# The first row gather after the expert stage: what it waits for, where its rows land, and where the output weights are split

### What is the reference?

```python
# 1. causal attention with a decay bias: 4 x 8 heads, 576 positions, head size 64
x = attention(q, k, v, s)                      # 2304 rows x 512
# 2. mixture of experts: 8 experts, two per row, hidden size 1024
logits = x @ w_gate + log1p(exp(x @ w_noise)) * noise
top2   = two largest logits; weights = softmax over the two
x      = sum over the two experts: weight * (relu(x @ w1[e]) @ w2[e])
# 3. a gated layer, hidden size 1536
out = (sigmoid(x @ w_gate) * (x @ w_val)) @ w_out
```

### Which lines change?

- `LAST_PARTS` goes from 4 to 2. The last block's `hsTh` is copied by ScalarE in two halves (`last_turned`), without the copy to `hsT`; VectorE subtracts each half from PSUM (PC) into `hsTl`, in place of GpSimd. This comes ahead of `mix_rows(0)` in VectorE's list.
- Group 0's gather waits for `h_made` = 43 (the last block's first-layer products), reads from `blocks_upto` how many blocks are in use, and waits for the stores of that many.
- The buffers of slot 1 are laid out anew: `y1`, `y2` and `gvh` over the high first-layer weights, `x2h`, `x2l` and `gvl` over the low first-layer weights, the high output weights in two tensors `WOh_a` and `WOh_b` over the second-layer weights; `gv` moves out of the slot.
- ScalarE's 12 copies of the output weights move behind group 0's `high_half`; VectorE's 12 subtractions all move behind `low_half` (`WO_FIRST` is gone).
- TensorE runs `keep_busy(4)` in place of `keep_busy(40)` ahead of the first `turn_rows`.
- SP issues one new transfer behind the loads of expert 1: 896 rows of `f_out` (the input `w_out`) from memory to memory, to the rows 4608 to 5503 of `y_d`, which are the places of blocks 36 to 42. ScalarE waits for it (`y_filled`) ahead of its loop over the blocks.

```diff
-LAST_PARTS = 4
-WO_FIRST = 6
+LAST_PARTS = 2
+WOA = 8
...
+        w1h = Places(nc, slot1)
+        y1 = [w1h(f"y1_{i}", [P, DM], F32) for i in range(GT)]
+        y2 = [w1h(f"y2_{i}", [P, DM], F32) for i in range(GT)]
...
             load_expert(1, 1, parts)
+            sp.dma_start(y_d[2 * N:BLOCKS * P, :], f_out[0:BLOCKS * P - 2 * N, :]).then_inc(y_filled, 16)
             sp.wait_ge(tab_ready, 1)
...
             rows_low(BLOCKS - 1)
             hidden_low(BLOCKS - 2)
-            hidden_low(BLOCKS - 1, LAST_PARTS)
...
-                    pool.wait_ge(y_stored, 16 * BLOCKS + 1)
+                    pool.wait_ge(h_made, BLOCKS)
+                    blocks_used = pool.value_load(blocks_upto[0:1, E - 1:E], min_val=1, max_val=BLOCKS)
+                    pool.wait_ge(y_stored, 16 * blocks_used + 1)
...
+            def last_turned():
+                act.wait_ge(h_turned, BLOCKS)
+                for n in range(LAST_PARTS):
+                    cols = slice(F // LAST_PARTS * n, F // LAST_PARTS * (n + 1))
                     nc.scalar.activation(hsTh[:, cols], PC[:, cols], ACT.Copy).then_inc(hT_copied, 1)
-                    nc.scalar.activation(hsT[:, cols], PC[:, cols], ACT.Copy).then_inc(hT_copied, 1)
...
             block_turned(0)
+            act.wait_ge(y_filled, 16)
             with act.Fori(1, BLOCKS - 1) as i_:
...
-            block_turned(BLOCKS - 1, LAST_PARTS)
+            last_turned()
             block_out(BLOCKS - 1)
-            act.wait_ge(wo_loaded, 48)
-            act.wait_ge(y_made, BLOCKS + 1)
-            for f in range(F2C):
-                nc.scalar.activation(WOh[:, f, :], wo_raw(f), ACT.Copy).then_inc(wo_hi, 1)
...
             for i in range(GT):
                 high_half(0, 0, i)
+            act.wait_ge(wo_loaded, 48)
+            act.wait_ge(y_made, BLOCKS + 1)
+            for f in range(F2C):
+                nc.scalar.activation(wo_high(f), wo_raw(f), ACT.Copy).then_inc(wo_hi, 1)
             groups(act, group)
...
-            output_low(range(WO_FIRST))
+            for n_ in range(LAST_PARTS):
+                cols = slice(F // LAST_PARTS * n_, F // LAST_PARTS * (n_ + 1))
+                dve.wait_ge(hT_copied, 2 * (BLOCKS - 1) + n_ + 1)
+                nc.vector.tensor_tensor(hsTl[:, cols], PC[:, cols], hsTh[:, cols].bitcast(F32), ALU.subtract
+                                        ).then_inc(hTl_done, 1)
             mix_rows(0)
             for i in range(GT):
                 low_half(0, 0, i)
-            output_low(range(WO_FIRST, F2C))
+            output_low(range(F2C))
             groups(dve, group)
...
-            keep_busy(BUSY[3])
+            keep_busy(BUSY[4])
             for i in range(GT):
                 turn_rows(0, i)
                 keep_busy(BUSY[4])
```

More of the change, by code:

```diff
@@ L257, in program @@
         raw_o_a = Places(nc, wo_at)("raw_o_a", [P, F2C - WOB, DM], F32)
[L259 to L270, removed]
+        slot1 = slots_at + slot_size
+        w1_size, w2_size = 4 * W1C, 4 * W2C
+        w1h = Places(nc, slot1)
+        y1 = [w1h(f"y1_{i}", [P, DM], F32) for i in range(GT)]
+        y2 = [w1h(f"y2_{i}", [P, DM], F32) for i in range(GT)]
+        gvh = [w1h(f"gvh{i}", [P, GN], F32R) for i in range(2)]
+        assert w1h.at <= slot1 + w1_size
+        w2h = Places(nc, slot1 + w1_size)
+        WOh_a = w2h("WOh_a", [P, WOA, DM], F32R)
+        assert w2h.at <= slot1 + slot_size // 2
+        w1l = Places(nc, slot1 + slot_size // 2)
+        x2h = [w1l("x2h0", [P, DC, GN], F32R)]
+        x2l = [w1l("x2l0", [P, DC, GN], F32R)]
+        gvl = [w1l(f"gvl{i}", [P, GN], F32R) for i in range(2)]
+        assert w1l.at <= slot1 + slot_size // 2 + w1_size
+        w2l = Places(nc, slot1 + slot_size // 2 + w1_size)
+        WOh_b = w2l("WOh_b", [P, F2C - WOA, DM], F32R)
+        fin = [w2l(f"fin{i}", [P, DM], F32) for i in range(GT)]
+        sig = w2l("sig", [P, GN], F32)
+        assert w2l.at <= free_at, (w2l.at, free_at)
         y = Places(nc, n_.at)
@@ L274, in program @@
         x2l.append(y("x2l1", [P, DC, GN], F32R))
-        assert y.at <= end, (y.at, end)
+        gv = Places(nc, g.at)("gv", [P, GN], F32)
+        assert max(y.at, g.at + 4 * GN) <= end, (y.at, g.at, end)
         def turning(g, i):
@@ L287, in groups, with wo_high @@
             group(GROUPS - 1, 1)
+        def wo_high(f):
+            return WOh_a[:, f, :] if f < WOA else WOh_b[:, f - WOA, :]
         def wo_low(f):
@@ L370, in program @@
         y_made = sem("y_made")
+        y_filled = sem("y_filled")
         y_copied = sem("y_copied")
@@ L560, in _ @@
                                  ).then_inc(fin_stored, 16)
+            sp.wait_ge(y_stored, 16 * BLOCKS + 1)
             sp.wait_ge(fin_stored, 16 * NT)
@@ L676, in rows_low, with hidden_low @@
                                         ).then_inc(xsl_done, 1)
[L678 to L685, removed]
+            def hidden_low(i):
+                pool.wait_ge(hT_copied, 2 * i + 2)
+                pool.sem_inc(pool_passed, 1)
+                nc.gpsimd.tensor_tensor(hsTl[:, :], hsT[:, :], hsTh[:, :].bitcast(F32), ALU.subtract
+                                        ).then_inc(hTl_done, 1)
             gather(0)
@@ L833, in block_hidden, with block_turned @@
                 nc.scalar.activation(hs[:, :], PB[:, :], ACT.Relu).then_inc(h_copied, 1)
-            def block_turned(i, parts=1):
+            def block_turned(i):
                 act.wait_ge(h_turned, i + 1)
-                for n in range(parts):
-                    cols = slice(F // parts * n, F // parts * (n + 1))
+                nc.scalar.activation(hsTh[:, :], PC[:, :], ACT.Copy).then_inc(hT_copied, 1)
+                nc.scalar.activation(hsT[:, :], PC[:, :], ACT.Copy).then_inc(hT_copied, 1)
+            def last_turned():
+                act.wait_ge(h_turned, BLOCKS)
+                for n in range(LAST_PARTS):
+                    cols = slice(F // LAST_PARTS * n, F // LAST_PARTS * (n + 1))
                     nc.scalar.activation(hsTh[:, cols], PC[:, cols], ACT.Copy).then_inc(hT_copied, 1)
-                    nc.scalar.activation(hsT[:, cols], PC[:, cols], ACT.Copy).then_inc(hT_copied, 1)
             def block_out(i):
@@ L1473, in multiply @@
                     last = three(outs[i], gvh[f % 2][:, P * i:P * i + P], gvl[f % 2][:, P * i:P * i + P],
-                                 WOh[:, f, :], wo_low(f), f == 0, f == F2C - 1)
+                                 wo_high(f), wo_low(f), f == 0, f == F2C - 1)
                 last.then_inc(multiplied, 1)
```

3 lines of the change are left out of this document (2 added, 1 removed).

### Where does the old version spend its time?

One profiled execution on the slowest core, in us unless ns is written; L12 is line 12 of the kernel. 1 busy time (PEld: TensorE's weight loads), 2 busy tenths in 40 slices (PEclk: granted clock), 3 DMA queues, 4 the chain that ended last, 5 costly groups with the idle time before them and its releaser, 6 DMA issues.

```text
span 1365.9 us, 23168 instructions
## 1 busy us (share of the span) xinstructions
PE 1278.0 (94%) x7510; PEld 1104.4 (81%) x7511; DVE 473.2 (35%) x806; ACT 491.5 (36%) x973; POOL 370.8 (27%) x367
## 2 busy tenths in 40 slices
PE   6999999837999999999999999899999998999998
PEld 5777777636887777878787888789999988999997
DVE  6777777693012111121303052133222221312211
ACT  5788886312333323333333333321212121121211
POOL 3222221344334444443445354321010010100000
PEclk8999999958999999999999999999999999999999
DMA  4232334331141465141515131121011010100000
GB/s 98 54 70 62 69 73 146 132 115 26 46 136 63 142 220 191 46 161 38 161 38 169 44 125 46 50 67 47 24 27 44 1 48 24 47 24 0 24 0 24
DMA packets 100306, 99.82 MB, mean 73 GB/s; under 512 B 70113, under 2 KB 70113, under 8 KB 100257
## 3 DMA queue, kind: packets, MB, share of 16 engines
q1 hardware_dynamic: 84096, 62.28, 15.5%
q0 software_dynamic: 7344, 20.87, 5.4%
q10 hardware_dynamic: 8816, 15.99, 3.2%
HBM read 78.22 MB, written 20.89 MB: 73 GB/s over the span
## 4 chain that ended last, share of the span: by engine, by line
PE 86%; DVE 5%; POOL 3%; issue 3%; ACT 2%; DMA 1%; ACTq 0%; DVEq 0%; POOLq 0%
PE PB L1367 9%; PE PB L1369 9%; PE PB L1368 9%; PE PD L1367 8%; PE PD L1369 8%; PE PD L1368 8%; PE PD L1310 4%; PE PA L1367 4%; PE PA L1369 4%; PE PA L1368 4%; PE PB L1291 4%; PE PC L1261 3%; POOL hsTl L684 3%; PE PC L1402 2%; PE PB L1293 2%
## 5 line engine op out<-in xcount | busy, mean ns | idle before, releaser
L684 POOL TENSOR_TENSOR hsTl<-hsT,hsTh 128x1024 fp32r<-128x1024 f32 (+1 forms) x46 | 124.6, 2711 | 176.8 <-ACT hsT L840 176.8
L1367 PE MATMUL PD<-WX,hsTh 128*128 x344 | 140.0, 407 | 18.1 <-POOL hsTl L684 18.1
L1117 DVE CAST WX<-raw 128x4096 fp32r<-128x4096 f32 x14 | 32.1, 2293 | 346.5 <-DMA raw<-in_moe_w 346.5
L1160 DVE TENSOR_TENSOR gv<-sig,PB 128x384 f32<-128x384 f32 x72 | 39.9, 554 | 308.6 <-PE PB L1369 304.0
L1367 PE MATMUL PB<-WX,xsTh 128*128 x344 | 137.6, 400 | 3.0 <-POOL xsTl L675 3.0
L1369 PE MATMUL PD<-WX,hsTl 128*128 x344 | 136.1, 396 | 0.0
L1368 PE MATMUL PD<-WX,hsTh 128*128 x344 | 136.0, 395 | 0.0
L1369 PE MATMUL PB<-WX,xsTl 128*128 x344 | 134.3, 391 | 0.0
L1368 PE MATMUL PB<-WX,xsTh 128*128 x344 | 134.1, 390 | 0.0
L747 ACT ACTIVATE prob<-scores,nmax 128x128 f32<-128x128 f32 (+4 forms) x160 | 96.0, 600 | 42.6 <-DVE nmax L960 40.7
L882 ACT ACTIVATE sig<-PA 128x384 f32<-128x384 f32 x72 | 35.4, 492 | 195.9 <-PE PA L1369 195.9
(11 more groups left out here) (218 smaller groups left out, 2717.6 us busy)
## 6 DMA issues: line engine op xcount, KB each, us to landing
raw<-in_moe_w SPq DMA_DIRECT2D x32, 1024.0 KB, 5.3
y_d<-ys ACTq DMA_DIRECT2D x43, 256.0 KB, 2.3
out<-fin SPq DMA_DIRECT2D x18, 256.0 KB, 2.1
qin<-in_q SPq DMA_DIRECT2D x32, 128.0 KB, 2.4
kin<-in_k SPq DMA_DIRECT2D x32, 128.0 KB, 2.4
vin<-in_v SPq DMA_DIRECT2D x32, 128.0 KB, 2.4
x_d<-xtok ACTq DMA_DIRECT2D x16, 256.0 KB, 2.0
raw_g<-in_moe_w_gate SPq DMA_DIRECT2D x4, 768.0 KB
```

The lines of the kernel that those rows point to most:

```text
L684: nc.gpsimd.tensor_tensor(hsTl[:, cols], hsT[:, cols], hsTh[:, cols].bitcast(F32), ALU.subtract).then_inc(hTl_done, 1)
L1160: nc.vector.tensor_tensor(gv[:, :], sig[:, :], PB[:, 512 * (f % 2):512 * (f % 2) + GN], ALU.mult).then_inc(gv_done, 1)
L1367: pe.matmul(acc, hi, w_hi, start=first, stop=False)
```

### What were the times without the change?

| what | us |
|---|---|
| median of 3 runs | 1366.41 |
| lowest and highest | 1362.87 and 1371.95 |
| span of the profiled execution | 1365.9 |
| TensorE busy in it | 1278.0 |
| expert stage, first row turned to last block's products | 315.85 to 876.31 |
| TensorE from the last block to the first gate product | 876.31 to 895.25 |

### Did it help?

Run time went down by 1.2%.

| | median | runs | span of the profiled execution |
|---|---|---|---|
| before | 1367.56 us | 4, 1362.87 to 1371.95 | 1365.9 us |
| changed | 1354.16 us | 4, 1352.21 to 1354.95 | 1353.3 us, own time 1354.95 |

The ratio is 0.9882 (95% interval 0.9854 to 0.9910), which is 16 us faster (12.3 to 20.0); the two medians of four runs differ by 13.4. Forecast were 12.9. That the time came out only 0.7 us from the forecast is in part luck: in three later comparisons, 57 runs, the kernel before had medians of 1368.2 to 1370.4, 1.7 to 4.0 us above the 1366.4 that the forecast started from, and this makes up for a gain that the sum didn't have.

A forecast was written before the change was run, and what follows sets the result against it. Bound where the stages meet: TensorE idles or runs filler for 18.9 us. First output product 12.85 us earlier (903.84 to 891.0), nothing else: 1366.4 - 12.9 = 1353.5 us; own range 1350 to 1357, 8 in 10 1348 to 1359.

The forecast's parts named there:

- The passage: From the last block's end to the first product with output weights, which was forecast 12.85 us earlier, at 891.0.
- The gather's wait: Group 0's gather on GpSimd would wait only for block 42's first-layer product (862.3), with first emission at 864.0.
- the gate: TensorE's first gate product of group 0, where the two stages meet; forecast at 881.8, 13.4 us earlier.
- the new wait: TensorE would wait 0.6 us before the first output product, since the output weights are now split later.
- The low part's chain: ScalarE's copy and VectorE's subtraction ahead of the last block's low products; TensorE would start these 0.4 us earlier.
- The new transfer: SP's 1.8 MB memory-to-memory transfer: 4.3 to 9 us, up to twice that, landing by 309, at no cost.
- nothing before it and nothing behind: In the sum: the only gain is 12.85 us at the first output product, none earlier or later in the kernel.
- from there on the stage runs as before: Gated stage: later chunks have a lag of one chunk again, and its remaining course is unchanged.
- Rival 1: Output weights hold the gated stage up longer, a chain 1.1 us longer: 1354.6; counted inside the forecast's 86%.
- Rival 2: Between block and gate, TensorE's clock falls (1357.5, chance 3%) or the gather is late (up to 1355.5, 5%).
- Rival 3: All 43 blocks count as in use, so the gather starts at 881.5 as before: 1366, chance 2%.
- Rival 4: The new transfer runs on one engine, 69 us, and holds the expert stage: 1376 or 1397, chance 4%.

The follow-up runs named there:

- wait_all: Changed kernel, but group 0's gather waits for the stores of all 43 blocks, as before the change; ratio to the kernel before 0.9976.
- old_split: Changed kernel with ScalarE's 12 output-weight copies ahead of `high_half` and 6 of VectorE's 12 subtractions ahead of the mixing; ratio to before 0.9931.
- gp_low: Changed kernel with the last block's low half on GpSimd again, in four parts, ahead of the gather; ratio to before 0.9929.
- busy40: Changed kernel with `keep_busy(40)` (80 filler instructions) ahead of the first turn in place of 4; ratio to before 0.9969.
- head_pad: Changed kernel with 72 filler instructions more at the program's start; one run, pause 5.6 us, 462.5 us from first output product to end.
- head_cut: Changed kernel with 32 filler instructions fewer, at the program's start and in the first block; ratio to before 0.9870.
- fill_only: Kernel before with only the new memory-to-memory transfer and ScalarE's wait for it added; ratio to before 0.9992.
- busy0: Changed kernel without the 32 filler instructions ahead of and between the first turns (`BUSY[4]` 0 in place of 4); ratio to before 0.9845.
- tail_fill: Changed kernel, output weights split earlier, filler around first turns removed, 20 filler instructions behind them, 20 fewer at program start; 1347.56 us, ratio to before 0.9834.

### Why was the prediction right, and where it was not?

**The passage was right step by step.** The gather's wait (counted blocks over before it begins, first-layer products of block 42 the last to come): emission 1.8 us behind them, 1.7 forecast; the third mix 10.8 us later, 10.3 forecast. From the last block's end to the gate 5.66 us, 5.9 forecast; the new wait 0.43, 0.6 forecast; to the first output product 14.7, 15.1 forecast. wait_all, old_split, gp_low and busy40 took the four parts back one by one, and the passage grew to 27.5, 21.8, 22.0 and 22.7 us. So the whole gain needs all four: the early gather, the new order, the low half's move and the shorter filler. Without the first nothing is left of it in the passage, without one of the others less than half.

**Small misses.** The forecast took the first output product of before from the chain at 903.84; the timeline has it at 903.68. So gate and value of two chunks take 8.4 us and not 8.6, the new wait should have come out at 0.8, and the gain at 12.7. The low part's chain gained 0.2 us (3.10 from the turning's start to the first product before, 2.91 now), not 0.4, since VectorE's end was followed by TensorE after 0.34 us, not the 0.14 taken from another place. The new transfer took 7.4 us, nearer the 9 from the whole loads than the 4.3 from the busiest slice. The first block was to be turned at 315.9 as before; it was turned at 317.5 in the first trace and at 315.0 in the second. The clock wasn't at 1.00 all the way from 876 to 900 as forecast: the stretch at 1.2 GHz in the last block reached past 876 in the first trace.

**What failed is in the sum: "nothing before it and nothing behind", and "from there on the stage runs as before".** Behind the passage 3.7 us went as well, not quite a third of the 12.9 that were sized. The forecast took the 72 filler instructions for dead weight in the passage alone. They also push the group loop back in TensorE's list, and the pause at the loop's jump back depends on its place: 5.0 to 5.6 us in the four builds with 72 more instructions ahead of the loop, 1.7 to 2.2 in the five builds with as many as the changed kernel, itself among them, none in four with 32 fewer. head_pad and head_cut moved it with filler elsewhere, so it isn't the filler's time or clock.

The queue of instruction fetches shows the difference between a pause and none: nine or ten packets more from the jump back on, or not one before the loop's end is near. Where the clock falls behind it, the pause costs more than its length. A short pause cost 1.9 and 2.1 us in all in the two traces in which the clock stayed at 1.00 (old_split, wait_all, against the 454.5 without pause) and 3.4 to 4.0 in the four in which 3.4 us at 1.2 GHz followed; the long one cost 6.9 to 8.0, 7.7 in the kernel before. So the place in the list settles the pause, and of the 3.7 us that were gained here 3.2 or 3.3 are its length; the rest hangs on the clock behind it.

The Trainium skill ("Runtime: NRT & Kernel Launch", instruction fetch mechanics) says that instructions come in blocks of 16 KB, 256 instructions, and that TensorE holds 128 KB of them. The 16 KB packets agree. It also says that a taken branch stalls on a fetch where its target lies outside the current window of two blocks. By that every build would stall at this jump; the four without a pause and without a fetch there speak against it. The loop is about 1600 instructions (319 in the 30 us of head_cut's row, for two groups of 75.7 us each), by the page's 256 an estimate of 6.3 blocks, so whether it touches one block more can decide whether its first ones are still held. That is argued and not shown: no run looks at what is held.

Why the long pause is 3 us longer than the short is not shown. In both a fetch starts 1.1 us before TensorE falls idle. In the long one a second starts before TensorE is back (1124.0 and 1127.8, back at 1130.5), in the short one it doesn't (1115.2, back at 1118.5).

**The chances.** The ratio says 1.2% faster (0.9 to 1.5). The prediction gave more than 1% a chance of 0.35 and less than that 0.62; the interval reaches under 1%, so the runs lean to the less likely side without settling it. With the pause's 3.7 us in it the sum would have been 16.6 us, 1.2%.

**The rivals.** Rival 1, the output weights as a bound: a wait of 0.43 us, its smallest form. Rival 2: the gather was early by 5 us; the clock held at 1.00 in the passage of the changed kernel in both its traces, but fell in two of the three without the fillers between the turns, so the row was no proof for less filler. Rival 3: it did not happen, since no wait for a store stands before the first emission; wait_all has the same wait and shows what it would have cost. Rival 4: the transfer landed in 7.4 us, far from the 69 of one engine, and fill_only is level with before.

**Open.** The expert stage ended between 874.1 and 886.7 us over the 14 traces, with one to six stretches at 1.2 GHz of 3.4 us or twice that behind 330 us, some at places that recur (near 415, 480 and 610 us), others in one trace alone. In the first trace of the change it ended 3.9 us later than before, which hid the gated stage's gain in the span. The gains by the runs agree, within their intervals, with those of the passage and what lies behind it alone, so the change does not seem to make it slower; no run here settles what brings a stretch.

### To carry to other kernels

When a profile shows "issue" in front of a loop's first instruction, compare the packets of the instruction queue between two builds: an edit that only adds or removes instructions ahead of the loop can move microseconds at its jump back. Sum a change up to the kernel's end, and time filler products as code as well as time. A wait taken away from one queue is worth what the work queued ahead of it lets through: here the gather, the low half, the weight split and the filler had to move together.

### What did the runs show of the hardware?

- The pause at a loop's jump back: none, 1.7 to 2.2 us, or 5.0 to 5.6 us, by the loop's place in TensorE's list; 24 fetches of 16 KB in the whole program without it, 34 with either.
- In busy0 TensorE's clock fell to the 1.2 GHz level behind 3.9 us in which it was busy for 1.49; in tail_fill, where 20 filler instructions made that 3.75, it stayed at 2.4 GHz. It is one trace of each. A stretch of 3.4 us at 1.2 GHz cost 1.6 us where TensorE was the bound (eight products 0.43 us apart in place of 0.23).
- A memory-to-memory transfer of 1.8 MB took 7.3 to 8.8 us from issue to landing in the twelve traces that have it, 7.3 or 7.4 in ten of them.
